# Attention and experts on one core: exponents scaled by GpSimd, ten heads with whole q and k, experts from step ten

## What was changed

The reciprocals of head n no longer go through a TensorE turn and DRAM: GpSimd multiplies each unit's exponents by them, in place, before the transposes, and VectorE only copies the outputs. Ten heads instead of two (RAW) take their scores from whole fp32 q and k, two units at once in the two halves of TensorE's rows; their q and k are neither rounded nor split, and all heads are loaded with both copies. ALONE goes from 11 steps to 10 and the loop from 35 to 34. There are three buffers of exponents instead of two. Before the first scores TensorE multiplies zeros eight times. In the steps before the experts the transposes come behind the attend matmuls. The values are loaded in one padded transfer a head instead of two.

```diff
-SLOTS = [(0, 1), (2, 3), (4,)]
+SLOTS = [(0, 2), (1, 3), (4,)]
+BANK_OF = {u: b for b, units in enumerate(SLOTS) for u in units}
-ALONE = HEADS + 3
-STEPS = NHEAD + 3
+ALONE = HEADS + 2
+STEPS = NHEAD + 2
-for _j, _n in enumerate([0, 1, 2, 1, 2, 1, 2, 1, 2, 2, 2, 4, 4, 4, 4]):
+for _j, _n in enumerate([0, 1, 2, 1, 2, 1, 2, 2, 2, 2, 4, 4, 4, 5]):
-RAW = 2
+RAW = ALONE
 QKBUFS = 3
+PBUFS = 3
+
+IDLE = 8
...
-            rows = DH if n < RAW else P
-            eng.dma_start(qk_raw[n % QKBUFS][0:rows, :], qk[n:n + 1, 0:rows, :].rearrange("a d s -> (a d) s"))\
+            eng.dma_start(qk_raw[n % QKBUFS][:, :], qk[n:n + 1, :, :].rearrange("a d s -> (a d) s"))\
                .then_inc(qk_in[n % QKBUFS], 16)
...
+            def scale(n):
+
+                pool.wait_ge(rows_set, PBUFS)
+                for u in range(UNITS):
+                    pool.wait_ge(inv_done, n + 1)
+                    tile = probs[n % PBUFS][:, PCOL[u]:PCOL[u + 1]]
+                    pool.tensor_scalar(tile, tile, inv[n % 2][:, u:u + 1], None, ALU.mult).then_inc(scaled[u], 1)
...
                 for c in FIRST_CHUNKS.get(j, ()):
                     weights_lo(c)
+                if live(j):
+                    scale(j)
...
-            def keep_inv(n):
...
-                dve.tensor_copy(inv_t(n), o_bank[1][0:UNITS, INV_COL:INV_COL + P]).then_inc(inv_kept, 1)
...
-                        for a in (x_row[:, 0:BANKC], o_bank[0][turn * DH:(turn + 1) * DH, :], inv_bc[rows, 0:BANKC])]
-                    last = dve.tensor_tensor(dst, src, by, ALU.mult)
+                                for a in (x_row[:, 0:BANKC], o_bank[0][turn * DH:(turn + 1) * DH, :])]
+                    last = dve.tensor_copy(dst, src)
...
             for j in range(STEPS):
                 if live(j):
                     add_bias(j, 2)
-                if live(j - 2):
-                    keep_inv(j - 2)
                 if live(j + 2) and j + 2 >= RAW:
                     make_k_hi(j + 2)
                 hook(j - 1, 1, piece)
                 if live(j - 2):
                     transposed(j - 2)
-                if live(j - 3):
-                    outputs(j - 3)
-                if live(j - 1):
-                    reciprocals(j - 1)
...
                 hook(j, 0, piece)
+                if live(j):
+                    reciprocals(j)
+                if live(j - 2):
+                    outputs(j - 2)
...
+            def whole_scores(n, banks):
+                raw = qk_raw[n % QKBUFS]
+                pe.wait_ge(qk_in[n % QKBUFS], (n // QKBUFS + 1) * 16)
+                for b in banks:
+                    need(pe, scores_read[b], n)
+                for u in sorted(chain(*(SLOTS[b] for b in banks))):
+                    b = BANK_OF[u]
+                    at, half = SLOTS[b].index(u) * SPAN, slice(b % 2 * DH, (b % 2 + 1) * DH)
+                    q0, k0, keys = u * P, max(u - 1, 0) * P, COL1[u] - COL0[u]
+                    last = pe.matmul(s_bank(n, b)[0:ROWS[u], at:at + keys], raw[half, q0:q0 + ROWS[u]],
+                                     raw[half, SEQ + k0:SEQ + k0 + keys], start=True, stop=True)
+                    if u == SLOTS[b][-1]:
+                        last.then_inc(scores_ready[b], 1)
...
-            def turn_inv(n):
-                pe.wait_ge(inv_done, n + 1)
-                pe.transpose(o_bank[1][0:UNITS, INV_COL:INV_COL + P], inv[:, :], ident[:, :]).then_inc(inv_turned, 1)
...
+            pe.wait_ge(idle_set, 1)
+            for i in range(IDLE):
+                pe.matmul(bank[5][:, 0:P], pt[:, 0:P], pt[:, 0:P], start=True, stop=True)
+            scores(0, (0, 1, 2))
...
             for j in range(STEPS):
                 if live(j + 1):
-                    scores(j + 1, 0)
-                    scores(j + 1, 1)
-                    if j + 1 <= S2_ALONE:
-                        scores(j + 1, 2)
+                    scores(j + 1, (0, 1, 2) if j + 1 <= S2_ALONE else (0, 1))
                 hook(j, 0, piece)
-                if live(j - 1):
+
+                if j >= ALONE and live(j - 1):
                     transposes(j - 1)
                 if live(j - 2):
                     attend(j - 2, 0)
...
-                if live(j - 1):
-                    turn_inv(j - 1)
+                if j < ALONE and live(j - 1):
+                    transposes(j - 1)
```

More of the change, by code:

```diff
@@ L45 @@
 PCOL = [sum(COL1[:_u]) - sum(COL0[:_u]) for _u in range(UNITS + 1)]
-SLOTS = [(0, 1), (2, 3), (4,)]
+SLOTS = [(0, 2), (1, 3), (4,)]
+BANK_OF = {u: b for b, units in enumerate(SLOTS) for u in units}
 LOTS = [((0, 1, 2, 3), 0, BANKC), ((4,), BANKC, SEQ)]
 O_COL = [0, SPAN]
-INV_COL = SPAN + DH
 BLOCKS = []
@@ L75 @@
 GROUP_STEPS = [[ALONE - 7 + 2 * k for k in range(KT)]]
-GROUP_STEPS += [[min(HEADS * r + 7 + k, STEPS - 2) for k in range(KT)] for r in range(1, BESIDE + 1)]
+GROUP_STEPS += [[min(HEADS * r + 6 + k, STEPS - 2) for k in range(KT)] for r in range(1, BESIDE + 1)]
 FIRST_CHUNKS = {}
 _c = 0
-for _j, _n in enumerate([0, 1, 2, 1, 2, 1, 2, 1, 2, 2, 2, 4, 4, 4, 4]):
+for _j, _n in enumerate([0, 1, 2, 1, 2, 1, 2, 2, 2, 2, 4, 4, 4, 5]):
     FIRST_CHUNKS[_j] = range(_c, _c + _n)
@@ L106, with attention_experts @@
 F_ORDER = [f for q in range(QUADS) for f in (q, q + QUADS)]
-INV_SLOTS = 4
 S2_ALONE = ALONE - 2
 VBUFS = 2
-RAW = 2
+RAW = ALONE
 QKBUFS = 3
-def attention_experts(nc, qk, va, vb, dp, w1, w2, out):
+PBUFS = 3
+IDLE = 8
+def attention_experts(nc, qk, va, dp, w1, w2, out):
     ctx = ExitStack()
@@ L182, in attention_experts @@
         bias = sb("bias", HEADS * SPAN, stack=place)
-        probs = [sb(f"probs{i}", PCOL[-1], stack=place) for i in range(2)]
+        probs = [sb(f"probs{i}", PCOL[-1], stack=place) for i in range(PBUFS)]
         pt = sb("pt", PTCOLS, stack=place)
-        inv_bc = sb("inv_bc", SEQ, stack=place)
         ident = sb("ident", P, stack=place)
-        neg_max = [sb(f"neg_max{i}", UNITS, stack=place) for i in range(2)]
-        sums = [sb(f"sums{i}", UNITS, stack=place) for i in range(2)]
+        neg_max = [sb(f"neg_max{i}", UNITS, stack=place) for i in range(PBUFS)]
+        sums = [sb(f"sums{i}", UNITS, stack=place) for i in range(PBUFS)]
         sums_eps = sb("sums_eps", UNITS, stack=place)
-        inv = sb("inv", UNITS, stack=place)
+        inv = [sb(f"inv{i}", UNITS, stack=place) for i in range(2)]
         place.close()
@@ L196, in attention_experts @@
         acc_dram = nc.dram_tensor("acc_dram", (NTOK, DM), F32, kind="Internal").ap()
-        inv_dram = nc.dram_tensor("inv_dram", (INV_SLOTS, UNITS * P), F32, kind="Internal").ap()
         bank = [ctx.enter_context(nc.psum_tensor(f"bank{i}", [P, BANKC], F32)) for i in range(8)]
@@ L208, in attention_experts @@
         y_later = [bank[2], bank[5]]
-        def inv_t(n):
-            return probs[n % 2][LASTQ:LASTQ + UNITS, PCOL[UNITS - 1]:PCOL[UNITS - 1] + P]
         def s_bank(n, b):
@@ L218, in attention_experts @@
         v_in = [sem(f"v_in{i}") for i in range(VBUFS)]
-        inv_in = [sem(f"inv_in{i}") for i in range(2)]
-        inv_out = [sem(f"inv_out{i}") for i in range(INV_SLOTS)]
-        v_zeroed = sem("v_zeroed")
+        idle_set = sem("idle_set")
         dist_made = sem("dist_made")
@@ L225, in attention_experts @@
         stats_set = sem("stats_set")
+        rows_set = sem("rows_set")
         act_ready = sem("act_ready")
@@ L234, in attention_experts @@
         inv_done = sem("inv_done")
-        inv_turned = sem("inv_turned")
-        inv_kept = sem("inv_kept")
+        scaled = [sem(f"scaled{u}") for u in range(UNITS)]
         pt_ready = [sem(f"pt_ready{j}") for j in range(2)]
@@ L274, in live @@
             return 0 <= n < NHEAD
-        def v_here(eng, n):
-            eng.wait_ge(v_zeroed, VBUFS)
-            eng.wait_ge(v_in[n % VBUFS], (n // VBUFS + 1) * 32)
         def hook(j, n, piece):
@@ L378, in load_v @@
                 need(sp, o_ready[1], n - VBUFS + 1)
[L379 to L382, removed]
+                sp.dma_start(v_raw[n % VBUFS][:, :], va[n:n + 1, :, :].rearrange("a p c -> (a p) c"))\
+                  .then_inc(v_in[n % VBUFS], 16)
             def load_chunk(c):
@@ L433, in piece @@
                     store_first(r, n)
[L435 to L449, removed]
             for n in range(QKBUFS):
                 load_qk(sp, n)
-            sp.wait_ge(v_zeroed, VBUFS)
+            sp.dma_start(share[:, :], dp).then_inc(dp_in, 16)
             load_v(0)
+            load_v(1)
+            load_qk(sp, QKBUFS)
             for c in range(STAGES):
                 load_chunk(c)
-            load_qk(sp, QKBUFS)
-            load_v(1)
-            sp.dma_start(share[:, :], dp).then_inc(dp_in, 16)
             for j in range(STEPS):
@@ L465, in _ @@
                     keep_x((j - ALONE) // HEADS)
-                if live(j - 2):
-                    store_inv(j - 2)
                 if j > 2 and live(j - 1):
@@ L470, in _ @@
                 for c in FIRST_CHUNKS.get(j + 1, ()):
[L471 to L476, removed]
```

(112 more changed lines are left out.)

## The computation

```python
def _attn_ref(q, k, v):                       # (4, 8, 576, 64) each, fp32
    scores = D ** -0.5 * np.matmul(q, k.transpose(0, 1, 3, 2))
    rel = pos[:, None] - pos[None, :]
    bias = slopes[:, None, None] * (-np.abs(rel))[None]      # one slope a head
    mask = (rel >= 0) & (rel < 128)
    scores = np.where(mask, scores + bias[None], -1e9)
    scores = scores - np.max(scores, axis=-1, keepdims=True)
    attn = np.exp(scores)
    attn = attn / (np.sum(attn, axis=-1, keepdims=True) + 1e-09)
    return np.matmul(attn, v)

def _moe_ref(x, domain_probs, w1, w2):        # x (2304, 512), w1 (4, 512, 1024), w2 (4, 1024, 512)
    p = domain_probs / (domain_probs.sum(-1, keepdims=True) + 1e-09)
    for e in range(4):
        h = np.maximum(x @ w1[e], 0.0)
        out += p[:, e:e + 1] * (h @ w2[e])
    return out
```

## Where the time went without the edit

| | |
|---|---|
| median of 3 runs (lowest, highest) | 920.53 us (919.77, 922.25) |
| the profiled execution: its time; its span | 923.48 us; 921.7 us |
| busy over the span: PE, PEld, DVE, ACT, POOL | 97%, 87%, 57%, 40%, 19% |
| mean granted TensorE clock over the span | 0.983 |
| granted clock from 30 to 40, 50 to 60, 60 to 70, 110 to 130 us | 0.69, 0.83, 0.68, 1.00 |
| POOL busy, 130 to 200 us | 25.86 of 70 us |
| first expert matmul starts (chain of waits) | 82.22 us |
| transposes of three heads start (chain of waits; the last two, heads two steps apart) | 47.51, 64.64, 77.56 us |

### One profiled run, no edit

One profiled execution on the slowest core, in us unless ns is written; L12 is line 12 of the kernel. 1 busy time (PEld: TensorE's weight loads), 2 busy tenths in 40 slices (PEclk: granted clock), 3 DMA queues, 4 the chain that ended last, 5 costly groups with the idle time before them and its releaser, 6 DMA issues.

```text
span 921.7 us, 14295 instructions
## 1 busy us (share of the span) xinstructions
PE 894.9 (97%) x5032; PEld 802.1 (87%) x5032; DVE 521.8 (57%) x1285; ACT 370.1 (40%) x998; POOL 178.4 (19%) x187
## 2 busy tenths in 40 slices
PE   6788999999999999999999999999999999999998
PEld 4667989889899898989989889899898898998996
DVE  5987787786543454743626827636368267264331
ACT  5666655555242233613506416224165153251320
POOL 4665733332031400000005220000033200000000
PEclk9878999999999999999999999999999999999999
DMA  6466545451131124132124342321242333303102
GB/s 189 154 196 214 163 133 186 128 180 51 57 109 58 53 82 140 46 115 92 58 82 136 92 152 78 115 92 45 82 137 90 115 128 94 113 1 114 58 30 74
DMA packets 58326, 97.46 MB, mean 106 GB/s; under 512 B 8816, under 2 KB 29456, under 8 KB 58256
## 3 DMA queue, kind: packets, MB, share of 16 engines
q1 hardware_dynamic: 54224, 80.03, 27.2%
q10 hardware_dynamic: 4032, 16.52, 5.7%
HBM read 72.85 MB, written 23.67 MB: 105 GB/s over the span
## 4 chain that ended last, share of the span: by engine, by line
PE 83%; DVE 5%; DMA 5%; POOL 3%; issue 2%; ACT 1%; SPq 1%; DVEq 0%; POOLq 0%
PE bank L1146 31%; PE bank L1128 19%; PE bank L1081 11%; PE bank L1090 11%; PE bank L1063 4%; PE bank L1031 3%; PE bank L1048 3%; DMA stage<-w 3%; POOL wc_lo L569 2%; DMA acc_dram<-acc 1%; PE bank L1071 1%; DVE probs L860 1%; DVE sums_eps L874 1%; ACT w_hi L600 0%; DVE acc L813 0%
## 5 line engine op out<-in xcount | busy, mean ns | idle before, releaser
L1128 PE MATMUL bank<-xc_hi,wc_hi 128*128 128x384 f32 x504 | 170.2, 338 | 2.6 <-ACT snap L633 2.4
L1128 PE MATMUL bank<-xc_hi,wc_lo 128*128 128x384 f32 x504 | 169.3, 336 | 0.0
L1146 PE MATMUL bank<-w_hi,hs_hi 128*128 128x512 f32 x432 | 168.3, 390 | 1.0 <-DVE hs_lo L805 1.0
L1128 PE MATMUL bank<-xc_lo,wc_hi 128*128 128x384 f32 x504 | 169.2, 336 | 0.0
L1146 PE MATMUL bank<-w_hi,hs_lo 128*128 128x512 f32 x432 | 168.4, 390 | 0.0
L1146 PE MATMUL bank<-w_lo,hs_hi 128*128 128x512 f32 x432 | 168.3, 390 | 0.0
L633 ACT ACTIVATE snap<-bank 128x384 f32<-128x384 f32 x108 | 52.9, 489 | 229.3 <-PE bank L1128 229.1
L813 DVE SCALAR_TENSOR_TENSOR acc<-bank,share,acc 128x512 f32<-128x512 f32 x54 | 40.4, 748 | 138.8 <-PE bank L1146 138.8
L569 POOL TENSOR_TENSOR wc_lo<-stage,wc_hi 128x256 fp32r<-128x256 f32 x36 | 28.2, 810 | 433.4 <-DVE w_sums L762 433.4
L1128 PEld LDWEIGHTS bank<-xc_hi,wc_hi 128*128 128x128 f32 x504 | 95.1, 189 | 6.0 <-ACT snap L633 3.9
L805 DVE SCALAR_TENSOR_TENSOR hs_lo<-snap,hs_hi 128x384 fp32r<-128x384 f32 x108 | 63.5, 588 | 60.4 <-ACT hs_hi L643 58.8
(11 more groups left out here) (87 smaller groups left out, 1485.2 us busy)
## 6 DMA issues: line engine op xcount, KB each, us to landing
stage<-w SPq DMA_DIRECT2D x128, 128.0 KB, 2.7
qk_raw<-qk ACTq DMA_DIRECT2D x28, 576.0 KB, 4.2
acc_dram<-acc SPq DMA_DIRECT2D x54, 256.0 KB, 2.0
acc<-acc_dram SPq DMA_DIRECT2D x54, 256.0 KB, 2.9
xs<-x_dram SPq DMA_DIRECT2D x16, 768.0 KB, 5.2
inv_bc<-inv_dram SPq DMA_DIRECT2D x32, 144.0 KB, 3.0
x_dram<-x SPq DMA_DIRECT2D x4, 1152.0 KB, 6.1
out<-acc SPq DMA_DIRECT2D x18, 256.0 KB, 2.0
```

What stands on the lines that cost most here:

```text
L1128: last = pe.matmul(ps[:, 0:GROUP], wt[:, w], xt[:, at], start=first and k == 0 and m == 0, stop=k == HALF_K - 1 and m == 2, skip_group_che ...
L1146: last = pe.matmul(y_later[t % 2][:, :], ht[:, h], wt[:, f * DM:(f + 1) * DM], start=at == 0 and m == 0, stop=at == FT - 1 and m == 2)
```

## Forecast, written ahead of the run

VectorE was taken to fill the steps before the experts, TensorE everything from there on. The terms -10.5 + 3.0 - 4.4 + 2.0 gave about -10 us, so 910.5 us, range 902 to 918.

## Measured

The edit cost 1.7% of the run time.

The changed kernel takes 934.96 us (median; 932.91 to 937.69), against 920.15 us before: ratio 1.0167, 95% interval 1.0125 to 1.0208. It is slower by 1.7%; the forecast was 910.5 us. The profiled execution took 935.32 us, with a span of 933.5 us.

What follows compares the result with a forecast made beforehand.

Steps and rivals of the forecast that it cites:

- The steps before the experts: Before the first expert matmul: one step less (6.5 us), lighter VectorE steps (5 us), loading 1 us later; experts 10.5 us sooner.
- The price of the scaling: On GpSimd: five more passes a head, at 0.738 us for 128x256 from the two-input subtraction, at most about 3.1 us.
- The allowance of 2 us of waiting: Where GpSimd also splits the first round's weights, beside the experts: TensorE waits, 2 us added.
- One more head beside the experts: Expert stage: one more head lies beside the experts, 0.93 + 1.02 + 1.03, about 3.0 us added.
- the turns of the reciprocals: Expert stage: some 22 turns of the reciprocals, 0.20 us each, go, saving 4.4 us.
- The other side: Scaling takes 6 us a head, GpSimd needs about 9 us in 24 steps of 7.5; near 945 us; slower 0.08.
- The rival causes: Whole scores, the extra head and scaling between exponents and transposes cost the time, whatever GpSimd's load; no chance given.

## Review

### Why the prediction was wrong

The main cause of the slowdown: multiplying the exponents by their reciprocals (the scaling) costs GpSimd 4.39 us a head, 140.6 us for 32 heads. With 2.8 us for the low parts of q and k (what rounding leaves over) and the gaps between its operations its step lasts 8.0 us, and 10.5 us where it also splits four blocks of weights. TensorE needs about 7.6 us for a step on average, so beside the first expert it waits for GpSimd, and the stage from the first expert matmul to the first of the seven products grows from 271.4 to 292.6 us. With all but two columns of each unit (128 queries of a head) left unscaled, and everything else of the change kept (the scaling nearly out, below), the kernel took 0.9921 of the time before; with the whole scaling it takes 1.0167.

That stage in us, cut at the same steps in every run, from the second step beside the expert on; GpSimd splits blocks of weights in the first eight steps and none in the next eight:

| | before | changed kernel | scaling nearly out | scaling as a product of two tensors | low part of the keys on VectorE |
|---|---|---|---|---|---|
| eight steps | 61.12 | 75.70 | 63.80 | 66.01 | 67.96 |
| the next eight | 61.13 | 64.64 | 60.70 | 60.74 | 61.68 |
| the rest (with one head more in all but the first column) | 139.85 | 143.09 | 143.03 | 143.02 | 143.04 |

Only part of the loss is TensorE standing still: it was idle for 11.2 us of that stage, 1.1 us before. After the waits it also ran slower. Its granted clock, 1.00 in this stage of the kernel before from 84 us on, was 0.50, the lower of its two levels (1.2 GHz of 2.4), from 101.2 to 104.4, 145.6 to 148.8 and 210.4 to 213.6 us, each time after waits for the scaling; at half speed these 9.6 us cost some 5 us, as an estimate.

Point by point:

- **The steps before the experts** were to save 10.5 us: 6.5 by one step less, 5 by a lighter VectorE, less 1 for loading, with the experts at 72 us. They do begin at 72.0 us, but by luck: VectorE, which the forecast took to fill these steps, no longer does, and GpSimd, busy 10.00 of 10 us, takes its place. With the scaling nearly out the experts begin at 60.8 us, so the rest of the change is worth about 21 us there, and GpSimd's load takes 11.2 us of it back (with it the granted clock from 20 us to the experts is 0.80, nearly without it 0.96). How much of the 21 us is VectorE's relief, no run shows. The first scores started at 4.75 us instead of 4.53, so the 1 us for loading was too much. The size was right by two errors: a saving put too low, and a load of GpSimd put at nothing in this stage.
- **The price of the scaling** is the step that failed. The forecast took the 0.738 us of a 128x256 subtraction of two tensors as an upper bound, 3.1 us a head. It costs 0.94 to 1.03 us and 4.39 us a head. Written as a multiplication of two tensors, with the reciprocals spread along the row, it takes 0.672 us and 2.87 us a head, and the kernel runs at 0.9994 of the time before. The bound was sound for that form and had no row behind it for the other. The Trainium skill, in "GPSIMD Engine Reference", section "Engine selection", has two-input operations on GpSimd about twice as slow as on VectorE and one-input ones roughly at line rate; by that the scaling, an operation on one tensor, would have been the cheaper form. These runs show the reverse, 987 ns against 672 for the same 128x256, and the measurement decides.
- **The allowance of 2 us of waiting** failed too, and by the forecast's own price: with the cheap form, below 3.1 us a head, the kernel is only as fast as before, not 10 us faster. In the stretch from 90 to 110 us GpSimd was busy 15.47 of 20 us before; some 2.65 steps of 7.56 us lie in it, and 3.1 us in each make 8.2 us more, 23.7 us of work in 20. With the cheap form GpSimd's steps with four blocks of weights are indeed 9 us and longer, and the first eight steps take 66.0 us instead of 61.1. The load had to be added up against TensorE's step; it was only listed.
- **One more head beside the experts, less the turns of the reciprocals**: +3.0 and -4.4 us. The head was priced well: the rest of the stage, which holds it, is 3.2 us longer in the changed kernel and in each of the three runs above. The turn was priced at the 0.20 us of its piece in the chain of waits. But where nothing disturbs the steps, eight of them went only from 61.13 us to 60.70 (scaling nearly out), 0.05 us a step. So the 22 turns were worth about 1.2 us, not 4.4.
- **The other side** was told with the right mechanism: GpSimd's step passing TensorE's, there with 6 us a head and 945 us. At 4.39 us a head the limit was already passed, and it got a chance of 0.08.

The rival causes did not hold. A scaling that stands late between the exponents and the transposes costs little by itself: with the keys' low part moved to VectorE and the scaling as long as before (1034 ns for 128x256), the ratio fell to 1.0069, and the second eight steps, in the table, are within 1.0 us of those with the scaling nearly out. The whole fp32 scores help: with two heads instead of ten taken so, the kernel took 957.5 us. With the scaling nearly out the stage is still 4.5 us longer than before (275.9 against 271.4): the table gives 3.2 us of that to the extra head and 2.7 us to the first eight steps, in which weights are split, and the other steps are 1.4 us shorter in all.

### What to carry to other kernels

Before work is moved to an engine with a low average share, add up that engine's work for one step of the stage it moves into, and hold it against the step of the engine that sets the pace: here 19% over the span hid 15.47 of 20 us just where the new work arrived. Price an operation by a row of the same form on the same engine; here the form with fewer tensors took longer. And a piece in the chain of waits is worth not its length but what the step shortens by when it goes.

### What the runs showed of the hardware

On GpSimd the multiplication by a column of reciprocals took 987 ns on average for 128x256 and 706 for 128x128, the multiplication of two tensors with a spread operand 672 and 401; two columns alone cost 314 ns. The former grew from 939 ns between 12 and 50 us to 1027 between 112 and 245; why is open, for VectorE was busier in the earlier stretch (28.67 of 38 us, against 85.41 of 133), and the two-tensor form did not grow (677 ns between 12 and 50 us, 680 between 107 and 240).

The Trainium skill, in "SBUF — State Buffer", section "Who interferes with whom", says that VectorE's operations with two inputs in SBUF contend with those of GpSimd that read it. Two blocks of weights on GpSimd took 1.41 us while VectorE stood idle (54.68 us in the changed kernel), 1.73 us beside a subtraction of two tensors on VectorE (63.48), and 2.03 us beside the subtraction of the keys there (62.53, with the keys' low part moved). That fits, but no run took it apart: with the scaling nearly out two blocks took 2.00 us (55.83) beside a rounding, a copy and a subtraction of only 0.54 us.

TensorE's granted clock was 0.83 between 100 and 110 us, and 0.50 from 101.2 to 104.4, after waits for the scaling; a 128x384 matmul then started every 0.32 us, and every 0.17 us at 1.00. So the waits cost more than their own length.
